# Softcapped attention and two dense layers: where ScalarE takes the high part of the transposed probabilities

## Chip, cores and metric

The kernel runs on one core of one Trainium2 chip. The metric is device time in microseconds, from the start of the launch to its end; of several runs the median counts. Three runs of the kernel before took 609.17, 606.30 and 608.24 us.

## What is computed

The reference, cut to what matters:

```python
# q, k, v: (2 batches, 12 heads, 448 rows, 64)
scores = matmul(q, k.T) / sqrt(64)
scores = cap * tanh(scores / cap)
attn = exp(scores - max(scores)); attn = attn / (sum(attn) + 1e-9)
x = matmul(attn, v)                   # laid out as 896 x 768
h = x @ w_in                          # first layer, 768 -> 2048
x = where(h > 0, h, exp(min(h, 0)) - 1) @ w_out
h = x @ w2_in                         # second layer
y = maximum(0.01 * h, h) @ w2_out
```

All in float32. TensorE takes the faster fp32r type, so each operand is held as a rounded *high part* and the remainder, the *low part*, and a product is two or three matmuls (high x high, low x high, high x low).

## The kernel before

**Slots.** Attention is done in 48 slots: slot k is half of head k // 2, that is two tiles of 112 rows by 448 columns. The five engines run programs of their own, in order, and are tied by semaphores. Each program has a loop over 55 steps, `for s in range(STEPS)`, and in a step each engine works on the slots that have come to its stage:

- TensorE at step s: `transposes(s - 2)` (eight 112 x 112 transposes of the exponentials into PSUM), chunks of the first layer, `score(s + 1)` (four matmuls into the two score banks), more chunks, and at odd steps `values((s - 5) // 2)` (eight matmuls), followed by more chunks. Where chunks stand is fixed by the tables `EARLY` (steps 20 to 29) and `MIXED` (steps 31 to 54); from step 34 to 47 an even step has four, an odd one two, and a chunk is three matmuls of 448 columns. A unit of the first layer is six chunks.
- ScalarE: `tanh(s)` from the score banks to SBUF (buffer `soft`, three slots), `exp(s - 1)` (two instructions in place, with row sums), then `unit(u)` for each unit that TensorE finished at step s - 1, then `p_high(s - 2)`, which copies the transposed probabilities from PSUM to their rounded high part. At steps 11, 13 and 15 a `w_high` follows.
- VectorE: `maxima(s)` (two instructions, a bound for the exponentials), `hidden(u)` for each unit that ended at step s - 1, `p_low(s - 2)` (transposed probabilities minus the high part), every other step a reciprocal and `take_o` (the values' result from PSUM).
- GpSimd: splits of q, k and v into high and low parts, denominators, `x_parts` (scaling and split of the attention's result, every fourth step from step 9), and low parts of weights, `split_w`.
- SyncE's queue issues all DMAs: q, k, v, the weights, and for each head a store and a broadcast load of the reciprocal denominators.

**Waits around the change.** `transposes(k)` (L997) waits for both exponentials of k. Up to k = 20 the results go in turn to two PSUM pairs (`probs_of`, L230), and transposes of k wait for the low part of k - 2; from k = 21 there is one pair, and they wait for the low part of k - 1. `p_high(k)` (L564) waits for the transposes of k and for the values of two heads before. `p_low(k)` (L707) waits for `p_high(k)`. `tanh(k)` (L546) waits for its scores and for the transposes of k - 3, `exp(k)` (L553) for the maxima of k. `score(k)` (L978) waits for tanh k - 1. `values(h)` (L1011) waits for the low part of slot 2h + 1, the split of v and the read of the result of head h - 1.

`unit(u)` (L641) on ScalarE is `hidden(u)`, a relu of the negated sum and an exponential of it (L582), and `w_high(u + 3)` (L573), the high part of the weights three units on. VectorE's `hidden(u)` (L733) waits for that exponential. `units_ending_at(s)` names units 0 at step 31, 1 and 2 at step 32, one at every even step from 34 to 46 (units 3 to 9), and one each at 49 and 51 to 53, two at 54.

After the loop come the rest of the first layer, its second half, the second layer, all bound to the same five programs; the high and low parts of probabilities play no part in them.

Of the kernel before, what the change touches and what calls it, by code (L numbers as in the profile page):

```python
# [19 lines left out]
SLOTS = 2 * NHEAD  # L20
# [53 lines left out]
def units_ending_at(s):  # L74

    if s not in MIXED:
        return []
    return [u for place in chunks_at(s) for u, cs in place if KC - 1 in cs]
# [65 lines left out]
def build(nc, qT, kT, v, w, cap, out, inv_rows):  # L144
    with ExitStack() as ctx:
# [84 lines left out]
        def probs_of(k):  # L230
            return mlp_ps if k < ALONE_P and k % 2 else probs_t

        def scores_of(k):
            return mlp_ps if k == 1 else scores
# [308 lines left out]
        def _(act):  # L543
            scale_reg = act.alloc_register("scale_reg")

            def tanh(k):  # L546
                act.wait_ge(scores_done, k + 1)
                if k >= SOFT:
                    act.wait_ge(transposed, k - SOFT + 1)
                nc.scalar.activation(soft[0:QT, k % SOFT, :, :], scores_of(k)[0:QT, :, 0:SEQ], ACT.Tanh,  # L550
                                     scale=scale_reg).then_inc(tanh_done, 1)

            def exp(k):  # L553
                h, half = divmod(k, 2)
                b, c = k % SOFT, k % 2
                act.wait_ge(neg_max_done, 2 * k + 2)
                if half == 0 and h >= 2:
                    act.wait_ge(den_done, h - 1)
                for t in range(2):
                    nc.scalar.activation(soft[0:QT, b, t, :], soft[0:QT, b, t, :], ACT.Exp, bias=neg_max[:, c, t:t + 1],  # L560
                                         scale=-1.0, accum_out=row_sum[:, h % 2, 2 * half + t:2 * half + t + 1]
                                         ).then_inc(exp_done, 1)

            def p_high(k):  # L564
                h, half = divmod(k, 2)
                act.wait_ge(transposed, k + 1)
                if h >= 2:
                    act.wait_ge(pv_done, h - 1)
                nc.scalar.activation(  # L569
                    p_hi[:, h % 2, :, half * 2 * QT:(half + 1) * 2 * QT].rearrange("p (a b) q -> p a b q", a=2),  # L570
                    probs_of(k)[0:QT, :, 0:SEQ].rearrange("p a (b q) -> p a b q", b=2), ACT.Copy).then_inc(p_hi_done, 1)

            def w_high(n):  # L573
                if item_name(n)[1] in SUMS:
                    act.wait_ge(*sum_done(n))
                else:
                    act.wait_ge(*loaded(ITEM_RAWS[n][0]))
                if place_user(n) is not None:
                    act.wait_ge(*done(place_user(n)))
                nc.scalar.activation(w_part(w_hi, n), w_source(n), ACT.Copy).then_inc(w_hi_done, 1)  # L580
# [60 lines left out]
            def unit(u):  # L641
                hidden(u)
                w_high(u + AHEAD)
# [5 lines left out]
            for s in range(STEPS):  # L649
                if s < SLOTS:  # L650
                    tanh(s)
                if 1 <= s <= SLOTS:
                    exp(s - 1)
                for u in units_ending_at(s - 1):
                    unit(u)
                if 2 <= s <= SLOTS + 1:
                    p_high(s - 2)
                if s in (11, 13, 15):
                    w_high((s - 11) // 2)
            for u in range(units_ending_at(STEPS - 1)[0], FIRST_UNITS):  # L660
# [504 lines left out]
```

## Time and profile before

| | |
|---|---|
| profiled execution, its own time | 605.08 us |
| its span on the core | 603.3 us |
| mean granted TensorE clock | 0.989 |
| median of three runs | 608.24 us (606.30 to 609.17) |
| first tanh, last tanh | 7.7 us, 188.2 us |
| high part of probabilities (L569) | 48 instructions, last at 198.4 us |
| ScalarE idle before L569, put down to the transposes | 16.0 us in 19 times |
| VectorE idle before L711 (low part), put down to the high part | 20.0 us in 24 times |

An engine's busy time is that of its compute instructions. PE is TensorE's matmuls, PEld its weight loads, ACT ScalarE, DVE VectorE, POOL GpSimd. A bracket at the end of an instruction's row says how long its engine had been idle and on what it waited. The instructions of ScalarE and VectorE overlap a little: the next starts somewhat before the one before has ended, so distances between starts are what an instruction costs. The attention loop fills the first 200 us; the remaining 400 are the layers.

### The profile page before, as it was taken

The numbers are of one execution on the slowest core, as the hardware profiler recorded it, in microseconds if no ns is written. First come the engines' busy times: TensorE is split into PE (matmuls) and PEld (weight loads), VectorE is DVE, ScalarE is ACT, GpSimd is POOL, SyncE is SP. The second block draws the span as 40 slices with busy tenths as digits, with TensorE's granted clock in tenths as the row PEclk, the third lists the DMA queues.
The fourth block names the chain that finished last, engine by engine and source line by source line (L and its number), as shares of the span: only waits on it lengthen the run. The fifth ranks groups of instructions, "written<-read, shape, count | busy, mean of one in ns | idle before, by whom it ended". The sixth has DMA issues, their size and how long they took to land. (4 is left out here: it accounts for less than half of the span.)

```text
span 603.3 us, 8512 instructions
## 1 busy us (share of the span) xinstructions
PE 556.1 (92%) x2856; PEld 500.4 (83%) x2856; DVE 469.8 (78%) x712; ACT 357.0 (59%) x607; POOL 285.9 (47%) x301
## 2 busy tenths in 40 slices
PE   4786799879998999999999999769999999999997
PEld 3675588768887899999999999659999997899997
DVE  5887778876776413699898999779998868999881
ACT  5997888898888454655554455434444544654440
POOL 6888988888876566554000003545565640000000
PEclk9999999999999999999999999889999999999999
DMA  5353334565422233333743432103211134446241
GB/s 167 100 167 112 87 96 107 141 177 120 106 84 59 61 117 105 118 105 104 263 134 118 167 104 79 52 5 90 65 52 53 54 104 157 158 156 205 84 143 67
DMA packets 34171, 67.05 MB, mean 111 GB/s; under 512 B 6864, under 2 KB 18768, under 8 KB 34128
## 3 DMA queue, kind: packets, MB, share of 16 engines
q1 hardware_dynamic: 34128, 66.51, 36.1%
q8 instruction: 23, 0.38, 0.3%
q14 instruction: 20, 0.16, 0.1%
HBM read 63.70 MB, written 2.80 MB: 110 GB/s over the span
## 5 line engine op out<-in xcount | busy, mean ns | idle before, releaser
L516 POOL TENSOR_TENSOR w_lo<-w_raw,w_hi 128x768 fp32r<-128x768 f32 (+1 forms) x62 | 101.8, 1644 | 151.6 <-ACT w_hi L580 150.9
L580 ACT ACTIVATE w_hi<-s_sum 128x768 fp32r<-128x768 f32 (+1 forms) x64 | 43.9, 686 | 75.4 <-DVE s_sum L806 51.9
L580 ACT ACTIVATE w_hi<-w_raw 128x768 fp32r<-128x768 f32 (+1 forms) x80 | 59.1, 741 | 33.0 <-PE o_ps L1026 15.7
L560 ACT ACTIVATE soft<-soft,neg_max 112x448 f32<-112x448 f32 x96 | 63.2, 665 | 1.7 <-DVE soft L704 1.7
L704 DVE TENSOR_SCALAR_CACHE_REDUCE soft<-soft,neg_abs 112x448 f32<-112x448 f32 x96 | 60.6, 668 | 2.2 <-ACT soft L550 1.9
L711 DVE TENSOR_TENSOR p_lo<-probs_t,p_hi 112x896 fp32r<-112x896 f32 x38 | 41.4, 1090 | 18.9 <-ACT p_hi L569 18.8
L516 POOL TENSOR_TENSOR w_lo<-s_sum,w_hi 128x384 fp32r<-128x384 f32 x32 | 38.4, 1219 | 32.5 <-ACT w_hi L580 32.5
L550 ACT ACTIVATE soft<-scores 112x896 f32<-112x896 f32 x47 | 43.1, 916 | 13.8 <-PE scores L994 13.8
L1024 PE MATMUL mlp_ps<-x_hi,w_hi 128*128 128x448 f32 x132 | 49.4, 374 | 0.0
L1007 PEld LDWEIGHTS probs_t<-ident,soft 112*112 112x112 f32 x304 | 32.0, 138 | 19.9 <-issue 14.9
L1007 PE MATMUL probs_t<-ident,soft 112*112 112x112 f32 x304 | 37.3, 267 | 11.9 <-DVE p_lo L711 11.0
L993 PE MATMUL scores<-k_hi,q_stack 128*112 128x448 f32 x94 | 37.8, 402 | 11.3 <-DVE k_lo L891 5.8
L1025 PE MATMUL mlp_ps<-x_lo,w_hi 128*128 128x448 f32 x132 | 48.2, 365 | 0.0
L1026 PE MATMUL mlp_ps<-x_hi,w_lo 128*128 128x448 f32 x132 | 48.2, 365 | 0.0
L1018 PE MATMUL o_ps<-p_hi,v_both 112*128 112x448 f32 x96 | 36.3, 378 | 10.0 <-POOL v_both L490 5.2
L569 ACT ACTIVATE p_hi<-probs_t 112x896 fp32r<-112x896 f32 x38 | 34.8, 916 | 16.5 <-PE probs_t L1007 16.0
L1019 PE MATMUL o_ps<-p_lo,v_both 112*128 112x448 f32 x96 | 35.8, 373 | 0.0
L994 PE MATMUL scores<-k_lo,q_stack 128*112 128x448 f32 x94 | 35.1, 373 | 0.0
L735 DVE SCALAR_TENSOR_TENSOR b<-act_g,mlp_ps 128x448 f32<-128x448 f32 x22 | 13.6, 618 | 25.6 <-ACT act_g L589 25.6
L806 DVE TENSOR_TENSOR s_sum<-w_raw 128x768 f32<-128x768 f32 (+1 forms) x32 | 28.8, 898 | 4.2 <-issue 2.2
L810 DVE TENSOR_TENSOR w_lo<-s_sum,w_hi 128x768 fp32r<-128x768 f32 x32 | 30.6, 956 | 1.6 <-ACT w_hi L580 1.6
L766 DVE TENSOR_TENSOR g_first<-b,g_first 128x896 fp32r<-128x896 f32 x24 | 30.0, 1251 | 0.8 <-ACT g_first L599 0.8
(218 smaller groups left out, 1709.8 us busy)
## 6 DMA issues: line engine op xcount, KB each, us to landing
w_raw<-w_units SPq DMA_DIRECT2D x120, 384.0 KB, 3.1
q_raw<-qT SPq DMA_DIRECT2D x24, 224.0 KB, 2.8
k_raw<-kT SPq DMA_DIRECT2D x24, 224.0 KB, 2.6
v_raw<-v_rows SPq DMA_DIRECT2D x24, 112.0 KB, 2.8
inv_all<-inv_rows SPq DMA_DIRECT2D x24, 112.0 KB, 3.2
y_t<-y_out SPq DMA_DIRECT2D x12, 224.0 KB, 2.9
inv_rows<-row_inv SPq DMA_DIRECT2D x24, 1.8 KB, 2.7
cap_col<-cap_value SPq DMA_DIRECT2D x1, 0.5 KB, 4.2
```

The source lines that it names most:

```text
L516: pool.tensor_tensor(w_part(w_lo, n), w_source(n), f32(w_part(w_hi, n)), ALU.subtract).then_inc(w_lo_pool, 1)
L550: nc.scalar.activation(soft[0:QT, k % SOFT, :, :], scores_of(k)[0:QT, :, 0:SEQ], ACT.Tanh, scale=scale_reg).then_inc(tanh_done, 1)
L560: nc.scalar.activation(soft[0:QT, b, t, :], soft[0:QT, b, t, :], ACT.Exp, bias=neg_max[:, c, t:t + 1], scale=-1.0, accum_out=row_sum[:, h ...
L580: nc.scalar.activation(w_part(w_hi, n), w_source(n), ACT.Copy).then_inc(w_hi_done, 1)
L704: nc.vector.tensor_scalar(soft[0:QT, b, t, :], soft[0:QT, b, t, :], neg_abs[0:QT, 0:1], BIG, ALU.mult, ALU.min, accum_out=neg_max[:, c, t: ...
L711: nc.vector.tensor_tensor(p_lo[:, h % 2, :, cols].rearrange("p (a b) q -> p a b q", a=2), probs_of(k)[0:QT, :, 0:SEQ].rearrange("p a (b q) ...
L993: nc.tensor.matmul(dst[0:QT, t, 0:SEQ], q_stack[:, b, rows], k_hi[:, b, :], start=True, stop=False)
L1007: last = nc.tensor.transpose(probs_of(k)[0:QT, c // 2, col:col + QT], soft[0:QT, k % SOFT, t, c * QT:(c + 1) * QT], ident[:, :])
L1018: nc.tensor.matmul(o_bank, v_both[:, b, c, :], p_hi[:, b, c, :], start=(c == 0), stop=False)
L1024: nc.tensor.matmul(dst, w_hi[:, r, blk], hi, start=start, stop=False)
L1025: nc.tensor.matmul(dst, w_hi[:, r, blk], lo, start=False, stop=False)
L1026: return nc.tensor.matmul(dst, w_lo[:, r, blk], hi, start=False, stop=stop)
```

## The change

ScalarE's step has `p_high(s - 2)` between `tanh(s)` and `exp(s - 1)`; before, it stood behind the exponentials and the units. What each instruction computes and waits for stays as it was, and so do the programs of the other engines.

```diff
             for s in range(STEPS):
                 if s < SLOTS:
                     tanh(s)
+                if 2 <= s <= SLOTS + 1:
+                    p_high(s - 2)
                 if 1 <= s <= SLOTS:
                     exp(s - 1)
                 for u in units_ending_at(s - 1):
                     unit(u)
-                if 2 <= s <= SLOTS + 1:
-                    p_high(s - 2)
                 if s in (11, 13, 15):
                     w_high((s - 11) // 2)
```

## Rows read from the trace of the kernel before

**Rows 1.** Page, busy time, share of the span and instructions.

```profile
PE 556.1 (92%) x2856; PEld 500.4 (83%) x2856; DVE 469.8 (78%) x712; ACT 357.0 (59%) x607; POOL 285.9 (47%) x301
```

**Rows 2.** Windows: stretch, its length, busy time by engine, granted clock, DMA.

```profile
core 0: us, PE busy (x) PEld busy (x) DVE busy (x) ACT busy (x) POOL busy (x), PEclk, DMA share, GB/s
56.00:80.00 24.00, 18.75 (x97) 16.05 (x98) 15.33 (x35) 16.05 (x33) 22.61 (x30) 0.86 0.33 86
118.00:134.00 16.00, 12.97 (x76) 11.35 (x76) 12.20 (x26) 14.60 (x28) 14.31 (x16) 1.00 0.72 220
205.00:500.00 295.00, 286.05 (x1396) 263.99 (x1395) 234.36 (x283) 144.41 (x226) 117.59 (x83) 0.99 0.31 100
```

**Rows 3.** Timeline of ScalarE, step 6: start, duration, instruction; two exponentials left out.

```profile
22.90 0.94 ACT L550 ACTIVATE soft<-scores 112x896 f32<-112x896 f32 x1
...
25.00 0.94 ACT L569 ACTIVATE p_hi<-probs_t 112x896 fp32r<-112x896 f32 x1
25.80 0.95 ACT L550 ACTIVATE soft<-scores 112x896 f32<-112x896 f32 x1
```

**Rows 4.** Timelines of GpSimd, TensorE and ScalarE, steps 8 to 22.

```profile
32.15 0.57 POOL L471 TENSOR_SCALAR k_hi<-k_raw 128x448 fp32r<-128x448 f32 x1 [1.75 <-PE scores L994]
...
56.85 0.44 PE L1018 MATMUL o_ps<-p_hi,v_both 112*128 112x448 f32 x1 [3.36 <-POOL v_both L490]
...
59.27 1.70 PE L1007 MATMUL probs_t<-ident,soft 112*112 112x112 f32 x8
...
73.34 0.44 PE L1018 MATMUL o_ps<-p_hi,v_both 112*128 112x448 f32 x1 [1.86 <-POOL v_both L490]
...
83.91 0.92 ACT L569 ACTIVATE p_hi<-probs_t 112x896 fp32r<-112x896 f32 x1 [0.35 <-PE probs_t L1007]
```

**Rows 5.** Timeline of ScalarE, high parts of slots 26 and 27.

```profile
106.22 0.92 ACT L569 ACTIVATE p_hi<-probs_t 112x896 fp32r<-112x896 f32 x1 [1.40 <-PE probs_t L1007]
...
109.40 0.92 ACT L569 ACTIVATE p_hi<-probs_t 112x896 fp32r<-112x896 f32 x1
```

**Rows 6.** Timelines of TensorE, ScalarE, VectorE, steps 40 and 41; one of seven pairs.

```profile
157.80 0.95 PE L1007 MATMUL probs_t<-ident,soft 112*112 112x112 f32 x8 [0.48 <-DVE p_lo L711]
...
158.79 0.92 ACT L569 ACTIVATE p_hi<-probs_t 112x896 fp32r<-112x896 f32 x1 [0.16 <-PE probs_t L1007]
...
161.84 0.93 PE L1007 MATMUL probs_t<-ident,soft 112*112 112x112 f32 x8
...
162.94 0.53 ACT L587 ACTIVATE act_g<-mlp_ps 128x448 f32<-128x448 f32 x1
...
164.11 0.62 DVE L735 SCALAR_TENSOR_TENSOR b<-act_g,mlp_ps 128x448 f32<-128x448 f32 x1 [0.34 <-ACT act_g L589]
...
165.65 1.09 DVE L711 TENSOR_TENSOR p_lo<-probs_t,p_hi 112x896 fp32r<-112x896 f32 x1 [0.92 <-ACT p_hi L569]
...
166.89 0.95 PE L1007 MATMUL probs_t<-ident,soft 112*112 112x112 f32 x8 [0.47 <-DVE p_lo L711]
```

**Rows 7.** Timelines of TensorE and ScalarE, steps 32 to 34 (transposes 30 to 32).

```profile
119.87 0.93 PE L1007 MATMUL probs_t<-ident,soft 112*112 112x112 f32 x8
...
124.03 0.95 PE L1007 MATMUL probs_t<-ident,soft 112*112 112x112 f32 x8 [1.18 <-DVE p_lo L711]
...
124.76 0.54 ACT L587 ACTIVATE act_g<-mlp_ps 128x448 f32<-128x448 f32 x1
...
126.55 0.52 ACT L587 ACTIVATE act_g<-o_ps 128x448 f32<-128x448 f32 x1
...
130.49 0.95 PE L1007 MATMUL probs_t<-ident,soft 112*112 112x112 f32 x8 [1.84 <-DVE p_lo L711]
```

**Rows 8.** Timelines of ScalarE and TensorE, steps 1 and 2 (second exponential, transposes 0).

```profile
10.65 0.66 ACT L560 ACTIVATE soft<-soft,neg_max 112x448 f32<-112x448 f32 x1
...
11.45 0.98 PE L1007 MATMUL probs_t<-ident,soft 112*112 112x112 f32 x8 [0.76 <-ACT soft L560]
```

**Rows 9.** Windows of 1 us each, columns as in rows 2.

```profile
58.00:59.00 1.00, 1.00 (x4) 0.87 (x4) 0.00 (x0) 0.00 (x0) 1.00 (x2) 0.50 0.25 85
74.00:75.00 1.00, 1.00 (x6) 0.89 (x6) 0.60 (x1) 1.00 (x4) 1.00 (x2) 0.85 0.38 115
```

## The prediction

> **What bounds the kernel now.** I read the busy shares first: TensorE leads at 92%, ScalarE has 59% [rows 1]. That mean mixes stages, so next came the table of windows. From 205 us on TensorE is busy 286 of 295 us and ScalarE under half [rows 2]; the change touches no loop there, so a delay collected before 205 us is still there at the end. The question is what ends last in the attention loop. It has three parts.
>
> *Steps 2 to 20.* From one tanh to the next are 2.90 us: 0.80 for tanh, 1.30 for the two exponentials, 0.80 for the high part, with no idle time [rows 3]. ScalarE is the bound at first. From about step 9 GpSimd catches up: it is busy 22.61 of 24 us from 56 to 80 [rows 2], and TensorE waits twice for its split of v, 3.36 and 1.86 us [rows 4].
>
> *Steps 20 to 31.* TensorE carries chunks of the first layer too, and has one buffer for transposed probabilities (transposes of k wait for the low part of k-1). On one side of a pair of steps high parts stand 3.18 us apart [rows 5]; the other side is TensorE's own work (scores, values, chunks).
>
> *Steps 32 to 49.* A pair of steps takes 166.89-157.80 = 9.09 us: 4.04 without a wait, then 5.05 that end with TensorE waiting 0.47 for a low part on VectorE [rows 6]. In each pair ScalarE also serves a finished unit (relu, exponential, high part of weights) and VectorE its `hidden(u)`, which stands in VectorE's program *ahead* of `p_low(s-2)`. Two such waits earlier, at steps 33 and 34, are 1.18 and 1.84 us [rows 7]; with seven late pairs of 0.48 that makes 6.4 us.
>
> **The change, part by part.** No instruction is added or removed, none changes shape, no DMA moves. On ScalarE's queue `p_high(s-2)` passes `exp(s-1)` and the units. It waits for the transposes of s-2, which wait for `exp(s-2)`, and that is now the last work of step s-1 but for a unit. Behind this wait stand `exp(s-1)`, the unit's relu and exponential, the weights' high part, and the next tanh; they are waited for by TensorE's next transposes, VectorE's `hidden(u)`, GpSimd's denominators and weight split, and the next scores.
>
> *New loop of one step:* second exponential, transposes, high part, exponentials. Second exponential to transposes 0.80 (10.65 to 11.45), transposes 0.98 [rows 8], their end to the high part 0.04 (158.75 to 158.79 [rows 6]), high part 0.80, first exponential 0.65 (half of the 1.30) [rows 3]: 3.27 against 2.90. The tanh (0.80) hides inside the 1.82 of waiting. So +0.37 a step where ScalarE is the bound. `w_high` at steps 11, 13 and 15 lies partly inside the same wait.
>
> *Steps 2 to 20, in time.* Bounds: 18 times 0.37 = +6.7 if nothing else bounds; -0.5 if GpSimd bounds throughout and a clock loss goes away. Between, by following the chain: at tanh 8 ScalarE is 6 x 0.37 = 2.3 late. GpSimd's work begins behind the scores of 9 (32.15 [rows 4]). They came 3.45 us after tanh 8 started (28.70, one 2.90 after the 25.80 of [rows 3]), because TensorE was still busy with values; the tanh and four matmuls alone need about 2, an estimate from the tanh's 0.95 and matmuls of under 0.4. So GpSimd is late by about 1.0, not 2.3, and from there it runs nearly unbroken, so its v splits are late by 1.0 as well. At the first TensorE wait (56.85) ScalarE is itself later, the gap shrinks from 3.36 to about 1.1 and the clock holds; the high part of 14 comes near 60.5, where the 1.70 us of slow transposes from 59.27 put it at 61. At the second (73.34) the gap grows from 1.86 to about 3.3, and I let the clock fall. The high part of 18 is then some 1.0 to 1.3 late, and now exp 19, which before ran during the wait, stands behind it. From there it is one 3.27 and then a stretch of TensorE's own work with values in it, which I put at 4.25 (a late one is 5.05-0.48 = 4.57 with one chunk more): the high part of 20 comes near 85.65 instead of 83.91 [rows 4]. I take **+1.75**.
>
> *Steps 20 to 31.* The 3.18 becomes 3.27, five times; the other half is TensorE's own work. **+0.45**. Bounds: 0, and five times 0.37.
>
> *Steps 35 to 47, the main term.* Where a unit has ended, VectorE takes `hidden(u)` first and `p_low` after it, in order. Before, unit and exponentials had started by the time the transposes came, and p_high stood last. Now all of it hangs on the transposes: transposes to high part 0.99 (157.80 to 158.79), high part 0.80, two exponentials 1.30, relu to VectorE's `hidden` 1.17 (162.94 to 164.11), `hidden` 0.62 and its issue, together 0.65, low part to next transposes 1.24 (165.65 to 166.89) [rows 3, 6]: 6.15 us against 5.05. The other half of the pair stays at 4.04: its exponentials are ready after 0.99+0.80+0.65+0.80 = 3.24. Thus +1.10 a pair, seven pairs (units 3 to 9): **+7.7**. The earlier high part buys nothing, since the low part is stuck behind `hidden(u)`. Bounds: 0.6 a pair if part of the relu or `hidden` overlaps in a way I don't see, 1.5 if a queue adds on.
>
> *Steps 32 and 33.* Transposes 30 to 31: 6.15 against 4.16; 31 to 32 with two units, a second unit coming 126.55-124.76 = 1.79 later: 7.94 against 6.46 [rows 7]. **+3.5**. Step 49, exp 47 behind the high part of 46: **+0.1**.
>
> Sum: 1.75 + 0.45 + 7.7 + 3.5 + 0.1 = 13.5 us. The profiled execution took 605.08 us, so 618.6 in its terms; it was quicker than the median of the three runs, 608.24, and against that the forecast is 621.7. I say 621.5.
>
> **A rule weighed.** TensorE's idle gap in each late pair grows from 0.5 to about 1.6 us. In this trace the clock stood at 0.50 from 58 to 59 us, after a gap of 3.36, and 0.85 from 74 to 75, after one of 1.86; in window 118 to 134, with a gap of 1.84, it was 1.00 [rows 2, 4, 7, 9]. So I keep it at full level (2.4 GHz) there. The Trainium skill ("TensorE: Matmul & The Clock Gate", HAM oscillation) describes kernels whose idle gaps recur with each iteration and which fall to the lower clock every time; by that rule the late pairs would pay for each gap, and the result is the first rival's.
>
> **Rivals.**
> 1. *The clock falls at each late gap* (1.2 GHz). One fall costs, by the rows, 0.75 on transposes (1.70 against 0.95) [rows 4, 6] and, where it holds for a block of matmuls beside them, as much again, an estimate: 1.5 together. Seven of them add 10.5: about 632. For it: the fall after 1.86. Against: the 1.84 that did nothing, with TensorE otherwise full, as here. 12%.
> 2. *The early steps are not absorbed:* GpSimd is late with ScalarE, and the bill is nearer 6.7 than 1.75: about 626.5. For it: GpSimd waited for scores at 32.15 [rows 4]; against: it was late by a step or more later on. 15%.
> 3. *Faster:* the early high part frees the low part and with it the transposes, so that the 6.4 us of waits in [rows 6, 7] go. With +1.75 of the early steps that is 603.6. It decides in one place: if from the transposes to the low part's end less than 5.05 us pass where a unit ended, which needs the unit's exponential to be over 1.1 us earlier than by my chain, or `p_low` not to wait behind `hidden`. VectorE's order in the code speaks against. 5%.
> 4. *No change:* the waits only change places; early delay eaten by GpSimd's backlog and late gaps filled by chunks. Chunks have fixed places on TensorE's queue, so I see no way. About 608; 5%.
>
> **How the numbers follow.** Forecast 63%. Within it, the terms' bounds give 617 to 626; run spread (606.3 to 609.17) adds one or two. Rival 2 is taken in, rival 1 mostly left out: 615.5 to 628.5 holds about 80%. A measurement can tell some 0.5%, 3 us, from no change: faster 5% (rival 3), within 0.5% 5% (rival 4), slower 90%.
>
> **What would show it.** Early: idle time of ScalarE before nearly every high part, put down to the transposes, 0.3 to 0.4 us each, a tanh period of 3.27. GpSimd's x_raw, v and k splits 1 us later, not 2.3. Late: high part before the exponentials, VectorE waiting for act_g, its low part right behind `hidden` with no wait for p_hi, transposes 6.15 and 4.04 apart. High part of 20 near 85.7, transposes of 47 some 13 us later than before; equal durations from there on. I am wrong if pairs stay at 9.1 or below, if the clock row of 134 to 200 us is under 0.95, or if the early part alone costs over 5 us.

## The result, and the profile after

The changed kernel takes **621.49 us** (median of 4 runs, 619.4 to 623.62), against 607.53 us for the kernel before (4 runs, 606.3 to 609.17): a ratio of **1.0238**, 95% interval 1.0209 to 1.0267, and medians 14.0 us apart. A ratio here is an estimate with an interval of its own; it is not the quotient of two medians (1.0230 here), and differs from it by up to 0.0014. Its profiled execution took 623.62 us with a span of 621.8 us, 18.5 us above the 605.08 and 603.3 of the one before; it was the slowest of its four runs, and the one before was quicker than any of its timed runs, so 4.6 of those 18.5 us are no part of the difference of the medians.

The page of the changed kernel, the busy times and then four groups of instructions (busy time, mean ns of one, then the engine's idle time before them and what ended most of it):

```profile
PE 564.7 (91%) x2856; PEld 505.4 (81%) x2856; DVE 469.8 (76%) x712; ACT 357.3 (57%) x607; POOL 285.2 (46%) x301
...
L569 ACT ACTIVATE p_hi<-probs_t 112x896 fp32r<-112x896 f32 x38 | 34.9, 919 | 38.4 <-PE probs_t L1007 38.4
L1007 PE MATMUL probs_t<-ident,soft 112*112 112x112 f32 x304 | 37.5, 268 | 20.2 <-DVE p_lo L711 15.5
...
L711 DVE TENSOR_TENSOR p_lo<-probs_t,p_hi 112x896 fp32r<-112x896 f32 x38 | 41.3, 1087 | 8.3 <-ACT p_hi L569 8.2
L735 DVE SCALAR_TENSOR_TENSOR b<-act_g,mlp_ps 128x448 f32<-128x448 f32 x22 | 13.6, 617 | 38.7 <-ACT act_g L589 38.7
```

Against [rows 1] the other engines have the same work: ScalarE has 357.3 us instead of 357.0, VectorE 469.8 both times. TensorE's 8.6 us more are the same 2856 matmuls; some of them ran at the lower clock, as rows further down show, and how the 8.6 us split up was not worked out. So most of the time is waiting. What has grown is the wait of ScalarE for the transposes (38.4 us; 16.5 before) and of VectorE's `hidden` for ScalarE's exponential (38.7; 25.6 before). What has shrunk is VectorE's wait for the high part (8.3; 18.9 before). The change took that wait away and put two others in its place. Idle time on ScalarE and VectorE costs nothing by itself. The row to watch is TensorE's: 20.2 us idle before transposes, 15.5 of them put down to the low part (11.9 and 11.0 before).

The late pair of steps, TensorE's transposes of slots 38, 39 and 40 in its timeline (start, duration, instruction, idle time before it); these answer to [rows 6]:

```profile
168.82 0.95 PE L1007 MATMUL probs_t<-ident,soft 112*112 112x112 f32 x8 [1.44 <-DVE p_lo L711]
...
172.87 0.93 PE L1007 MATMUL probs_t<-ident,soft 112*112 112x112 f32 x8
...
178.89 0.95 PE L1007 MATMUL probs_t<-ident,soft 112*112 112x112 f32 x8 [1.44 <-DVE p_lo L711]
```

One interval is 4.05 us (4.04 before), the other 6.02 instead of 5.05. ScalarE's timeline inside the long one, with the first of the two exponentials:

```profile
173.83 0.92 ACT L569 ACTIVATE p_hi<-probs_t 112x896 fp32r<-112x896 f32 x1 [1.00 <-PE probs_t L1007]
174.65 0.66 ACT L560 ACTIVATE soft<-soft,neg_max 112x448 f32<-112x448 f32 x1
...
175.95 0.53 ACT L587 ACTIVATE act_g<-mlp_ps 128x448 f32<-128x448 f32 x1
```

And VectorE's:

```profile
177.12 0.62 DVE L735 SCALAR_TENSOR_TENSOR b<-act_g,mlp_ps 128x448 f32<-128x448 f32 x1 [2.18 <-ACT act_g L589]
177.66 1.08 DVE L711 TENSOR_TENSOR p_lo<-probs_t,p_hi 112x896 fp32r<-112x896 f32 x1
```

This is the mechanism. The high part ends at 174.75 (173.83 + 0.92), yet the low part, which needs only that, starts at 177.66. It stands behind `hidden`, VectorE idles 2.18 us for the unit's exponential, and that exponential stands behind a high part that waited 1.00 us. From transposes to transposes the starts give 0.96 + 0.82 + 1.30 + 1.17 + 0.54 + 1.23 = 6.02.

Where the delay arises, by the start of a slot's transposes in the two traces:

| transposes of slot | before | changed | delay | added since the row above | forecast |
|---|---|---|---|---|---|
| 20 | 82.94 | 86.54 | 3.60 | 3.60 | 1.75 |
| 30 | 119.87 | 124.69 | 4.82 | 1.22 | 0.45 |
| 32 | 130.49 | 138.60 | 8.11 | 3.29 | 3.5 |
| 46 | 194.23 | 209.15 | 14.92 | 6.81 | 7.7 |
| 47 | 197.41 | 213.28 | 15.87 | 0.95 | 0.1 |
| end of span | 603.3 | 621.8 | 18.5 | 2.6 | 0 |

The windows of the changed kernel (stretch, length, busy times, granted clock, DMA share, GB/s); the first two answer to [rows 2]:

```profile
56.00:80.00 24.00, 16.45 (x93) 13.58 (x93) 16.06 (x34) 17.18 (x34) 23.00 (x28) 0.93 0.31 76
118.00:134.00 16.00, 11.46 (x64) 9.52 (x62) 10.23 (x23) 13.03 (x27) 10.40 (x15) 0.92 0.51 154
150.00:170.00 20.00, 17.12 (x101) 15.17 (x100) 12.78 (x28) 15.42 (x31) 15.85 (x20) 1.00 0.43 109
190.00:212.00 22.00, 18.33 (x102) 16.24 (x101) 14.02 (x30) 16.57 (x33) 10.60 (x14) 0.95 0.22 72
```

GpSimd is as full from 56 to 80 us as before (23.00 of 24), and the clock there rose from 0.86 to 0.93. In the middle of the late pairs it is 1.00. It is below that around 132 us and again from 210 us, each time behind a longer gap, as TensorE's timeline has it (one matmul after each gap):

```profile
130.72 1.02 PE L1007 MATMUL probs_t<-ident,soft 112*112 112x112 f32 x8 [3.05 <-DVE p_lo L711]
...
132.13 0.57 PE L1025 MATMUL mlp_ps<-x_lo,w_hi 128*128 128x448 f32 x1
...
209.15 0.95 PE L1007 MATMUL probs_t<-ident,soft 112*112 112x112 f32 x8 [2.23 <-DVE p_lo L711]
...
210.30 0.57 PE L1025 MATMUL mlp_ps<-x_lo,w_hi 128*128 128x448 f32 x1
```

A matmul of 448 columns is 0.36 to 0.37 at 2.4 GHz; 0.57 is 1.2 GHz, and starts go from 0.20 to 0.37 apart.

### The profile page after: what moved, and what is told of

It reads as the page before. It is cut to its first block and busy times, and to the rows that moved or that the text cites. A ratio compares the mean times of both kernels' runs of the same rounds, so it can differ in the third digit from the quotient of the medians.

```text
span 621.8 us, 8512 instructions
## 1 busy us (share of the span) xinstructions
PE 564.7 (91%) x2856; PEld 505.4 (81%) x2856; DVE 469.8 (76%) x712; ACT 357.3 (57%) x607; POOL 285.2 (46%) x301
## 5 line engine op out<-in xcount | busy, mean ns | idle before, releaser
L569 ACT ACTIVATE p_hi<-probs_t 112x896 fp32r<-112x896 f32 x38 | 34.9, 919 | 38.4 <-PE probs_t L1007 38.4
L1007 PE MATMUL probs_t<-ident,soft 112*112 112x112 f32 x304 | 37.5, 268 | 20.2 <-DVE p_lo L711 15.5
L1007 PEld LDWEIGHTS probs_t<-ident,soft 112*112 112x112 f32 x304 | 32.1, 138 | 28.6 <-issue 18.9
L516 POOL TENSOR_TENSOR w_lo<-s_sum,w_hi 128x384 fp32r<-128x384 f32 x32 | 38.4, 1216 | 33.1 <-ACT w_hi L580 33.0
L735 DVE SCALAR_TENSOR_TENSOR b<-act_g,mlp_ps 128x448 f32<-128x448 f32 x22 | 13.6, 617 | 38.7 <-ACT act_g L589 38.7
L994 PE MATMUL scores<-k_lo,q_stack 128*112 128x448 f32 x94 | 36.4, 387 | 0.0
```

The lines of the kernel that those rows point to most:

```text
L516: pool.tensor_tensor(w_part(w_lo, n), w_source(n), f32(w_part(w_hi, n)), ALU.subtract).then_inc(w_lo_pool, 1)
L994: last = nc.tensor.matmul(dst[0:QT, t, 0:SEQ], q_stack[:, b, rows], k_lo[:, b, :], start=False, stop=True)
L1007: last = nc.tensor.transpose(probs_of(k)[0:QT, c // 2, col:col + QT], soft[0:QT, k % SOFT, t, c * QT:(c + 1) * QT], ident[:, :])
```

## The experiments

Theory T: the cost sits in the late pairs, because the low part waits on VectorE behind `hidden`, which waits on ScalarE behind a high part that waits for transposes. The early steps cost little, since GpSimd bounds them. Rivals: the early steps are not absorbed (E), and the clock pays for each late gap (C). Three kernels make the change in one stretch of steps only, one is the changed kernel again, and the others change a queue order. The kernels ran in three sets, each on one chip beside its own runs of the kernel before, so that kernel has three medians below: 608.17 us (e1 to e4), 607.04 (e5, e6, e9, e10) and 608.03 (e12 to e15).

### The change in parts of the loop

```diff
+                early = s < 22          # e1;  s >= 32 in e2;  22 <= s < 32 in e14
                 if s < SLOTS:
                     tanh(s)
+                if early and 2 <= s <= SLOTS + 1:
+                    p_high(s - 2)
                 if 1 <= s <= SLOTS:
                     exp(s - 1)
                 for u in units_ending_at(s - 1):
                     unit(u)
-                if 2 <= s <= SLOTS + 1:
+                if not early and 2 <= s <= SLOTS + 1:
                     p_high(s - 2)
```

**Steps 2 to 21 (e1).** Expected:

> Only steps 2 to 21 take the high part early. My forecast's early term: transposes of slot 20 come 1.75 us later than before and the total grows by about that. The trace of the changed kernel put them 3.6 us later, and by it the total grows by 3.6. Rival, nothing is absorbed by GpSimd: slot 18 times 0.37, +6.7 us. Rival, the early steps are free and all of the loss is late: within 1 us.

Measured: 608.11 us (10 runs) against 608.17 (19 runs), ratio 1.0002 (0.9978 to 1.0026). In its trace the transposes of slot 20 start 1.17 us later than in the trace of before, those of slot 47 still 1.09. The early part alone costs about 1.1 us in a trace and nothing that the medians can tell. The 3.6 of the first trace of the changed kernel is not its price, and E, at 6.7, falls.

**Steps 32 on (e2).** Expected:

> Only steps from 32 on take the high part early. Chain through hidden(u): transposes 30 to 31 take 6.0 us, 31 to 32 7.9, seven late intervals with a unit 6.0 instead of 5.05, the others stay 4.04; slot 46 comes 10 to 11 us later than before, total +10 to +11. Rival, the loss goes by ScalarE's idle time before the high part (38.4 us in 36 waits, 18 of them from step 32): about half of the 14 us, +7. Rival, the clock is what costs late: granted clock from 134 to 200 us under 0.95.

Measured: 618.03 us (4 runs) against 608.17, ratio 1.0161 (1.0125 to 1.0198), +9.9 us. TensorE's transposes in e2 (three lines more in its file, so L1010 here is L1007):

```profile
165.46 0.95 PE L1010 MATMUL probs_t<-ident,soft 112*112 112x112 f32 x8 [1.45 <-DVE p_lo L714]
...
169.50 0.93 PE L1010 MATMUL probs_t<-ident,soft 112*112 112x112 f32 x8
...
175.52 0.95 PE L1010 MATMUL probs_t<-ident,soft 112*112 112x112 f32 x8 [1.44 <-DVE p_lo L714]
```

4.04 and 6.02, to 0.01 us the pair of the full change. Most of the loss is here. In this trace slot 30 stands 0.81 us earlier and slot 46 11.53 us later than before: 12.3 us, where the forecast has 3.5 + 7.7 = 11.2 and the first trace of the changed kernel 10.1. The 2.2 us above that trace come behind slot 31, with a granted clock of 0.81 from 131 to 140 us: 8.57 us to slot 32 instead of 7.88, and 5.63 to slot 33 instead of 4.05. The price of the waits alone is nearer the 10.1, and the median says 9.9.

**Steps 22 to 31 (e14), one execution.** Expected:

> Only steps 22 to 31 take the high part early. By the traces of the changed kernel and of the first run, transposes of slot 30 come 1.2 us later against slot 20 than before (my forecast said 0.45). If it is the tanh that delays the scores on TensorE: intervals with values 0.15 to 0.2 longer, the others 0.08. Rival, it needs the early steps too: no growth. Nothing changes after slot 31.

Measured: 610.95 us, one execution, beside 608.03. In the trace the delay grows from slot 20 to slot 30 by 1.20 us, where the forecast had 0.45. Two of TensorE's transposes, of slots 25 and 26, hint at why:

```profile
100.90 0.98 PE L1010 MATMUL probs_t<-ident,soft 112*112 112x112 f32 x8 [0.28 <-ACT soft L560]
...
105.54 0.93 PE L1010 MATMUL probs_t<-ident,soft 112*112 112x112 f32 x8
```

The interval with values in it, 100.90 to 105.54, is among those that grew, by 0.15 to 0.2 us each; the others grew by 0.08. The forecast had it as TensorE's own work. But the scores in it start 0.90 us after the transposes (101.80), 0.72 before, and the tanh that they wait for ends at 101.66. That is read from the order of the rows and was not tried by itself. From slot 30 to slot 47 this trace collects 2.6 us more, 1.6 of them behind slot 32, where the granted clock from 131 to 140 us is 0.81 and the next interval is 5.67 us instead of 4.05. So its one time says little about the stretch.

The three parts, +0.0, +9.9 and +2.9 (one execution), give 12.8 of the 14.0.

### The changed kernel again (e15), one execution

The diff is that of the change. Expected:

> The changed kernel once more. Its profiled execution was 18.5 us above that of before, the medians 14.0 apart. If falls of the granted clock make the difference: late intervals again 6.03 and 4.04, slot 46 about 15 us later than before, and time that differs from the first trace comes with a different number of half-clock stretches. Rival, the layers after the loop are slower by 2.6 us in each execution of this kernel.

Measured: 619.88 us, span 618.1. The delay of slot 20 is **1.38** us here instead of 3.60, that of slot 30 2.55, of slot 46 12.50, of 47 12.57 and of the end 14.8. The late intervals are again 6.02 and 4.04 us, as expected; that slot 46 would come about 15 us late was missed, and the difference lies mostly at the start of the trace, where the granted clock reads 1.00 in both. The transposes of slot 20 in e15:

```profile
84.32 0.93 PE L1007 MATMUL probs_t<-ident,soft 112*112 112x112 f32 x8
```

The first trace is 2.2 us later by slot 20, and 1.6 of them stand by slot 2 (19.53 against 17.95 us); the rest comes in steps of 0.5 and 0.4 us between 57 and 72 us, of which 0.2 are lost again, and was not followed. TensorE's timeline of the changed kernel's first trace:

```profile
10.18 0.57 PE L994 MATMUL scores<-k_lo,q_stack 128*112 128x448 f32 x1
...
11.44 1.74 PE L1007 MATMUL probs_t<-ident,soft 112*112 112x112 f32 x8
...
15.48 1.74 PE L1007 MATMUL mlp_ps<-ident,soft 112*112 112x112 f32 x8 [0.81 <-ACT soft L560]
```

The same in e15:

```profile
10.57 0.37 PE L994 MATMUL scores<-k_lo,q_stack 128*112 128x448 f32 x1
...
11.39 0.98 PE L1007 MATMUL probs_t<-ident,soft 112*112 112x112 f32 x8 [0.45 <-ACT soft L560]
```

Same kernel, same program order, and in one execution TensorE stays at durations of 1.2 GHz until 18 us, in the other until 10. The new loop has the transposes on its ring, so 0.76 us more on two of them is paid twice; in the order of before, where ScalarE waited for them once, for 0.2 us, in the first 56 us, some of it would have been hidden. That last point was not tried.

### Which queue order holds the low part

**Low part ahead of `hidden` on VectorE, with the change (e3).**

```diff
+                if 2 <= s <= SLOTS + 1:
+                    p_low(s - 2)
                 for u in units_ending_at(s - 1):
                     hidden(u)
-                if 2 <= s <= SLOTS + 1:
-                    p_low(s - 2)
```

> The changed kernel, and on VectorE p_low(s-2) ahead of hidden(u). If the loss comes from the low part standing behind hidden(u): late intervals fall from 6.0 to what TensorE's own work takes, 4.6, a pair to 8.6 us, below the 9.1 of before; transposes 30 to 31 about 3.2, 31 to 32 about 4.6; total near that of the kernel before, 604 to 609. Rival, what costs is that exponentials stand behind the high part on ScalarE: late intervals stay at 5.5 to 6, total 617 to 621.

Measured: 616.66 us (4 runs), ratio 1.0154 (1.0113 to 1.0196). The expectation of 604 to 609 is missed by far. TensorE's transposes in e3:

```profile
149.28 0.95 PE L1007 MATMUL probs_t<-ident,soft 112*112 112x112 f32 x8 [1.28 <-DVE p_lo L711]
...
153.72 0.93 PE L1007 MATMUL probs_t<-ident,soft 112*112 112x112 f32 x8
...
159.00 0.95 PE L1007 MATMUL probs_t<-ident,soft 112*112 112x112 f32 x8 [1.10 <-DVE p_lo L711]
```

The interval with a unit did fall, from 6.02 to 4.44 us, as T says. The one without, 4.05 before, rose to 5.28. GpSimd and VectorE in it:

```profile
154.33 1.85 POOL L516 TENSOR_TENSOR w_lo<-w_raw,w_hi 128x768 fp32r<-128x768 f32 x1 [3.01 <-ACT w_hi L580]
156.27 0.20 POOL L497 TENSOR_SCALAR row_den<-row_sum 112x4 f32<-112x4 f32 x1
```

```profile
156.50 0.18 DVE L721 RECIPROCAL row_inv<-row_den 112x4 f32<-112x4 f32 x1 [2.33 <-POOL row_den L497]
...
157.77 1.08 DVE L711 TENSOR_TENSOR p_lo<-probs_t,p_hi 112x896 fp32r<-112x896 f32 x1
```

A second queue of the same shape lay behind the first. The denominators, 0.20 us of work, stand on GpSimd behind `split_w`, which waits 3.01 us for ScalarE's `w_hi` and then takes 1.85. VectorE's reciprocal waits 2.33 us for them, and the low part stands behind the reciprocal and the two `maxima` of the next step. T was right on `hidden` and incomplete on what comes next.

**Both orders turned, with the change (e10).** e3, and on GpSimd:

```diff
+                if s % 2 == 1 and 0 <= (s - 3) // 2 < NHEAD:
+                    denominators((s - 3) // 2)
                 for u in units_ending_at(s - 1):
                     split_w(u + AHEAD)
-                if s % 2 == 1 and 0 <= (s - 3) // 2 < NHEAD:
-                    denominators((s - 3) // 2)
```

> The changed kernel with low part ahead of hidden(u) and denominators ahead of the weight split. If the 5.4 us intervals without a unit in the third run came from VectorE's reciprocal waiting for denominators behind the weight split: they return to 4.04 to 4.3 and the others stay 4.45 to 4.6, slot 46 comes 2 to 3 us after that of before, total 608 to 610. Rival, the early high part itself keeps them long: above 5, total 615 to 617 as in that run.

Measured: 608.31 us (10 runs) against 607.04 (29 runs), ratio 1.0011 (0.9987 to 1.0035). TensorE in e10:

```profile
160.92 0.93 PE L1007 MATMUL probs_t<-ident,soft 112*112 112x112 f32 x8
...
165.22 0.95 PE L1007 MATMUL probs_t<-ident,soft 112*112 112x112 f32 x8
```

The interval is 4.30 us, and a pair takes 8.7. TensorE's waits for the low part between 134 and 200 us, 10.2 us in the changed kernel and 8.9 in e3, are gone from the list, and against the kernel before nothing is left of the 14 us. So the loss in the late pairs needs the queue order behind the high part. That the early place then costs nothing is not shown: the two moves also take away waits that the kernel before had, and e9 below has the comparison with the place alone changed.

### Other places for the high part

**Between the exponentials and the units (e4).**

```diff
                 if 1 <= s <= SLOTS:
                     exp(s - 1)
+                if 2 <= s <= SLOTS + 1:
+                    p_high(s - 2)
                 for u in units_ending_at(s - 1):
                     unit(u)
-                if 2 <= s <= SLOTS + 1:
-                    p_high(s - 2)
```

> The high part between the exponentials and the units. ScalarE then waits for no transposes it did not wait for before: early steps as before (2.90). Late: the unit's relu is 0.8 us later, the low part still behind hidden(u), transposes at 4.96 instead of 5.05; total within 1 us of before. Rival, any place ahead of the units costs as much as the change did late: +7 us or more.

Measured: 608.15 us (10 runs), ratio 1.0004 (0.9979 to 1.0029). Passing the units alone neither gains nor loses. The loss needs the high part to pass the exponentials, which with the changed order hang on the transposes; by e10 it also needs the old queue orders of VectorE and GpSimd.

**e4 with the low part first (e5).** Expected:

> As the first kernel of this set, with the denominators left behind the weight split. If that order matters without the changed kernel's early high part too: the gain is smaller by 0.3 us or more a pair, 604 to 608. If it matters only there: as the first kernel.

Measured: 607.55 us (10 runs), ratio 1.0 (0.9978 to 1.0022). In every second pair of its trace an interval of 5.43 us (158.15 to 163.58) stands beside one of 4.45: what the low part gains where a unit ended, the denominators take back.

**e5 with the denominators first as well (e9).** Expected:

> High part between the exponentials and the units, low part ahead of hidden(u) on VectorE, denominators ahead of the weight split on GpSimd. If both queues were what stood in the way: no late wait of TensorE for the low part, intervals 4.57 and 4.04, a pair 8.6 instead of 9.1, seven pairs and steps 32 to 34 together 5 to 6 us less than before: 602 to 604, ratio near 0.991. Rival, late steps are bound elsewhere and the waits only change places: within 2 us of before.

Measured: **601.34 us** (6 runs, 600.03 to 604.36; 602 to 604 expected) against 607.04, ratio 0.9901 (0.9866 to 0.9936). It beats the kernel before by 1.0%, and the changed kernel, timed in another set, by about 3%. TensorE and then VectorE in e9:

```profile
155.20 0.93 PE L1007 MATMUL probs_t<-ident,soft 112*112 112x112 f32 x8
...
159.22 0.93 PE L1007 MATMUL probs_t<-ident,soft 112*112 112x112 f32 x8
...
163.64 0.93 PE L1007 MATMUL probs_t<-ident,soft 112*112 112x112 f32 x8
```

```profile
161.39 1.09 DVE L711 TENSOR_TENSOR p_lo<-probs_t,p_hi 112x896 fp32r<-112x896 f32 x1
162.40 0.61 DVE L735 SCALAR_TENSOR_TENSOR b<-act_g,mlp_ps 128x448 f32<-128x448 f32 x1
```

A pair takes 8.44 us (9.09 before, 10.07 changed), and none of the three waits for another engine. The transposes come with no gap for the low part, so TensorE's own work is what is left of the pair.

e9 and e10 were timed in one set and differ only in whether the high part stands behind the exponentials or ahead of them: 601.34 against 608.31 us. So with both queues cleared the early place still costs 7.0 us, where with the old queue orders it costs about 13 (621.49 against the 608.15 of e4, in different sets). In the traces e10 is 4.1 us behind e9 by slot 30 and 7.0 by slot 32, where TensorE waits 2.68 us for the low part of a weight (at 129.93 us) and then runs at the lower clock; the seven late pairs add 0.7. The queue order explains the late pairs; the rest of the price belongs to the place, and most of it was not taken apart.

### The queue moves without the change

Three kernels leave the high part last, as before: e6 has only VectorE's move, e12 only GpSimd's, e13 both.

> The kernel before, with the low part ahead of hidden(u) on VectorE alone. The high part still stands last on ScalarE, so the low part waits for it either way and hidden(u) comes later: nothing gained, late intervals 5.05 or longer by up to the 0.6 of hidden, total 607 to 613. Rival, VectorE's order alone is worth the gain: 602 to 605.

> The kernel before with denominators ahead of the weight split on GpSimd alone. If the gain of 6 us needs all three moves: within 1 us of before, late intervals 5.05. Rival, the reciprocal behind the weight split is what bounds the late steps: 601 to 604.

> The kernel before with both moves on VectorE and GpSimd, high part left last. The low part cannot start before the high part, which stands behind the unit on ScalarE: late intervals stay at 5.05, total within 1 us of before. Rival, the place of the high part does not matter once the two queues are clear: as the 601.3 of the kernel with all three.

Measured, in the same order: 606.83 us against 607.04, ratio 0.9991 (0.9966 to 1.0016); 606.67 against 608.03, 0.9988 (0.9963 to 1.0013); 608.78 against 608.03, 0.9999 (0.9971 to 1.0028); 10 runs each. As expected, none gains. TensorE in e13:

```profile
159.54 0.95 PE L1007 MATMUL probs_t<-ident,soft 112*112 112x112 f32 x8 [0.47 <-DVE p_lo L711]
...
163.59 0.93 PE L1007 MATMUL probs_t<-ident,soft 112*112 112x112 f32 x8
...
168.64 0.95 PE L1007 MATMUL probs_t<-ident,soft 112*112 112x112 f32 x8 [0.47 <-DVE p_lo L711]
```

4.05 and 5.05, within 0.01 us those of before. With the high part behind the unit on ScalarE, it bounds the low part whichever way VectorE and GpSimd stand. So three things hold the pair at 9.09 us: the high part's place, `hidden` ahead of the low part, and the denominators behind the weight split. Each move alone (e4, e6, e12), and the pairs of moves tried (e5, e13), bring nothing; all three bring 5.7 us (e4 with GpSimd's move alone was not tried).

## Why the prediction was right

Forecast 621.5 us, measured 621.49; the range of 615.5 to 628.5 and the 90% for slower held. That the hundredths meet is luck: the parts are off by more, both ways.

- **The late pairs** (7.7 forecast, 6.81 measured). The chain is right link by link, from `hidden` ahead of `p_low` to exponentials that hang on the transposes, and e3 and e10 bear it out by taking links out: the interval with a unit falls from 6.02 us to 4.44 to 4.47 in e3 and 4.44 to 4.70 in e10. The price of a long interval was 6.15 and is 6.02. Two links came out shorter: transposes to high part 0.96 instead of 0.99, and `hidden` to low part 0.54 instead of 0.65, since VectorE starts the next instruction before the last has ended. Seven times 0.13 is the 0.9 missing.
- **Steps 32 and 33** (3.5 forecast, 3.29 measured). Intervals of 6.03 and 7.88 against a forecast of 6.15 and 7.94.
- **Steps 2 to 20** (1.75 forecast; 3.60, 1.38 and, in e1, 1.17 measured). The size is borne out twice; in the first trace the delay is larger, by the slow start of TensorE. GpSimd's row of step 9 in e15 answers to the 32.15 of [rows 4], and was forecast for 33.1:

```profile
33.20 0.57 POOL L471 TENSOR_SCALAR k_hi<-k_raw 128x448 fp32r<-128x448 f32 x1 [1.75 <-PE scores L994]
```

  What follows from it went otherwise. The wait for the split of v at 73.34 was to grow to 3.3 us and the clock to fall; in e15's timeline of TensorE no wait for that split is over 1 us. The two longest gaps are these, and the clock of 56 to 80 us rose from 0.86 to 0.93 (e15 too) and 1.00 (e1):

```profile
63.15 0.98 PE L1007 MATMUL mlp_ps<-ident,soft 112*112 112x112 f32 x8 [1.48 <-ACT soft L560]
...
67.28 0.44 PE L1018 MATMUL o_ps<-p_hi,v_both 112*128 112x448 f32 x1 [2.20 <-DVE x_raw L730]
```

  So the ring of exponentials, transposes and high part and the returned clock nearly balance, at a delay near that forecast: right in its size, only half right in its path. The loop of one step came out in two sizes, as ScalarE's timeline of the changed kernel has it:

```profile
39.23 0.90 ACT L550 ACTIVATE soft<-scores 112x896 f32<-112x896 f32 x1
40.48 0.92 ACT L569 ACTIVATE p_hi<-probs_t 112x896 fp32r<-112x896 f32 x1 [0.35 <-PE probs_t L1007]
...
42.59 0.90 ACT L550 ACTIVATE soft<-scores 112x896 f32<-112x896 f32 x1
```

  3.36 from tanh to tanh where values stand between, and 3.29 or so elsewhere (22.66 to 25.95), against the 3.27 put down; the wait of 0.35 before the high part is the one foretold.
- **Steps 20 to 31** (0.45 forecast, 1.22 measured, 1.20 in e14). The mis-sized term: "the other half is TensorE's own work" failed, as the rows of e14 suggest because that half holds the scores, and they wait for the tanh.
- **After the last pair** (0.1 forecast, 0.95 and 2.6 measured). The 0.95 is the clock, which fell at 210 us, and e15, where no such fall came, has 0.07. The 2.6 after slot 47 is not the change's, as far as the traces go. Up to 403 us in the trace of before the delay stays at 15.9. There TensorE waits in both for a low part of the layers (5.81 and 5.71 us) and starts again at the lower clock. The last matmul of 0.57 or 0.58 us behind that gap, first before, then changed:

```profile
405.32 0.58 PE L1024 MATMUL mlp_ps<-p_hi,w_hi 128*128 128x448 f32 x1
```

```profile
424.58 0.57 PE L1024 MATMUL probs_t<-p_hi,w_hi 128*128 128x448 f32 x1
```

  That is 2.4 us behind the end of the gap in one and 5.7 in the other, and costs 1.5 us. The rest comes from about 520 us on, where the changed kernel's matmuls start 0.207 us apart and those of before 0.203 (the last section has rows). Neither belongs to the change: the same low clock lasts 5.4 us in e9, which is faster by 6 us, and 3.9 in e15, and against the trace of before the layers take 2.9 us longer in e9 and 2.2 in e15. So the base of the sum was one quick execution, and setting the sum against the median is what kept it from spoiling the forecast.
- **The clock rival** (12%). TensorE's gap before the transposes grew from 0.48 to 1.44 us and came back with every pair, with the clock at 1.00 from 150 to 170 us; from 134 to 200 us it is 0.99. It fell behind gaps of 3.05 and 2.23. Here a gap of 1.44 in every 10.07 us, with TensorE working in between, brought no fall. The Trainium skill ("TensorE: Matmul & The Clock Gate", HAM oscillation) has the clock fall in every iteration of a loop whose waits are some 3 to 5 us. The late gaps are shorter, so that rule need not hold for them, and the prediction stretched it; the one gap of that size here, 3.05 us before the transposes of slot 31, was followed by a fall. Of the rival's 10.5 us, one fall of about 1 us came true, at slot 46. Its price of 1.5 us for a fall is borne out in e4, e13 and e14, where one came at slot 32 and the next interval is 5.64 to 5.67 us instead of 4.04 or 4.05.
- **Early steps not absorbed** (15%): ruled out by e1. **Faster** (5%) named a condition, a low part that does not wait behind `hidden`, that is necessary but not enough: e9 meets it and gains, e3, e5, e6, e10 and e13 meet it and do not. **No change** (5%): ruled out by the ratio.
- **Two slips in the sums.** Six times 0.37 is 2.2, not 2.3. And the bounds given for the terms, added to 608.24, give 615.5 to 630.9 and not 617 to 626; the measured time lies in both.

## What to carry to other kernels

Before moving an instruction that waits for another engine to an earlier place in an in-order queue, list what it now stands in front of, and follow each of those to whoever waits for it: here a high part that came earlier made the low part that needs it later, because the consumer's queue had another wait ahead of it. In this kernel the producer moved forward brought a profit only once its consumer was next in line on its own engine, and on the engine behind that; three moves that each bring nothing (ratios 1.0004, 0.9991, 0.9988) together brought 1%. It also matters what it passes: ahead of the exponentials instead of behind them, the same high part threw 7.0 us away again. Set a sum made on one trace against the median of the runs, and take a second trace before a difference of 2 us in one stretch is put down to the change.

## What of the hardware was unexpected

- **When TensorE reaches its full clock varies from execution to execution.** The same program had matmuls of 0.57 us until 18 us in one execution and until 10 us in another, and it moved the early part by 1.6 us. The column of the granted clock does not show it. The window of the changed kernel's first trace with those matmuls of 0.57 and transposes of 1.74 reads 1.00:

```profile
12.00:16.00 4.00, 3.19 (x14) 2.41 (x13) 2.38 (x5) 3.24 (x7) 2.02 (x4) 1.00 0.37 115
```

  At the beginning of a trace durations say more than the clock column.
- **A gap of idle time decides by more than its length.** 1.44 us, seven times, did nothing; 1.86 us lowered the clock in the trace of before [rows 4, 9], 1.84 in another stretch did not [rows 2, 7], and 2.23 us before slot 46 lowered it in one trace of the changed kernel and not in the other, e15, where the same row has the same 2.23 us and the next transposes come 3.25 us later (206.73, 209.98) instead of 4.13. Before the transposes of slot 32, gaps of 1.73 us (e4), 1.81 (e13) and 1.85 (e14) went with matmuls of 0.57 us behind them, and 1.84 (before), 1.85 (e6) and 1.86 (e1, e12) with 0.36 or 0.37. What else decides was not tried.
- **At the full clock TensorE has two paces, 2% apart, that the clock column does not tell apart.** In long stretches without a wait, matmuls of 448 columns start 0.2027 us apart on average in some executions and 0.2067 in others, 2% more. From 430 to 500 us it is 0.2067 in e15, e9 and e1 and 0.2027 in the traces of before, e12 and the changed kernel; the last has 0.2067 from 540 us to its end. The column reads 1.00 in all. Windows of 30 us, first before, then e15:

```profile
440.00:470.00 30.00, 30.00 (x150) 27.80 (x149) 26.48 (x41) 14.79 (x30) 17.18 (x16) 1.00 0.18 53
```

```profile
440.00:470.00 30.00, 30.00 (x147) 27.25 (x146) 26.24 (x40) 13.55 (x28) 16.62 (x16) 1.00 0.17 54
```

  It is worth about 2 us in 100, as much as the unexplained differences between traces above. What sets it was not tried.
